# Fused attention and two MLP layers on one core: who splits the second layer's rows and when, how its weight units are spread over the first chunk, and who copies the last PSUM banks

### Which function is being tuned?

```python
# attention: batch 4, heads 8, seq 576, head_dim 64; block-causal mask of 64
scores = q @ k.T / sqrt(64); attn = softmax(masked scores); a = attn @ v
x = a as (2304 tokens, 512)
# first MLP (d_ff 2048)
h = x @ w_in;  g = h * tanh(softplus(h));  x2 = g @ w_out
# second MLP (d_ff 1536)
xn = x2 / sqrt(mean(x2 * x2) + 1e-6) * rms_g
out = (silu(xn @ w_gate) * (xn @ w_val)) @ w_out2
```

### What does the change do?

1. In the last chunk of the first MLP, `xn_high(0, 0)` on ACT is issued in step 6 straight behind `exp_h`, ahead of `g_high` and `inverse`; before, it was behind both. The low half of these rows is written by DVE in step 7 (`x_low`, line 837), no longer by POOL. In the chunks of the second MLP DVE writes it in step 9. POOL keeps only the squares.
2. The weight units are spread anew: unit 5 leaves step 6 and unit 6 leaves step 7; units 5, 6 and 7 are split between the two MLPs; steps 0 to 4 of the first chunk take four units each (8 to 27), step 5 takes 28 to 30, step 6 takes 31, step 8 takes 32 and 33, step 9 takes 34 and 35, steps 7, 10 and 11 none.
3. At the end PE raises a semaphore for each finished bank. ACT copies banks 4 and 5, DVE copies bank 6. SP stores the first and the third part, ACT issues the store of the second.
4. DVE's loop over the middle chunks holds two chunks a turn, since `x_low` needs the buffer's parity; POOL's loop holds one.

```diff
-        UNITS2_AT = ([], [], [0], [1], [2], [3], [4, 5], [6])
-        UNITS2_THEN = [[u for u in range(7 + 3 * f, 10 + 3 * f) if u < UNITS2] for f in range(F2)]
+        UNITS2_AT = ([], [], [0], [1], [2], [3], [4], [])
+        UNITS2_BETWEEN = [5, 6, 7]
+        UNITS2_THEN = [list(range(8 + 4 * f, 12 + 4 * f)) for f in range(5)] + \
+            [[28, 29, 30], [31], [], [32, 33], [34, 35], [], []]
@@ sync
-                for j in range(3):
+                for j in range(3) if c < CHUNKS - 1 else (0,):
                     sp.wait_ge(o_out, 3 * c + j + 1)
+                    sp.dma_start(out_rows(c, j), osb[j][:]).then_inc(o_stored[j], 16)
+            sp.wait_ge(o_last, 1)
+            sp.dma_start(out_rows(CHUNKS - 1, 2), osb[2][:]).then_inc(o_stored[2], 16)
@@ gpsimd
-            def x_low(c, n, par):
-                pool.wait_ge(xH_done, n + 1)
-                pool.tensor_tensor(xHL[par][:, 1], xraw[:], xHL[par][:, 0].bitcast(F32), ALU.subtract)\
-                    .then_inc(xL_done, 1)
@@ scalar, chunk1
                     exp_h(s, j)
+                    if last and j == 6:
+                        xn_high(0, 0)
                     if j >= 1 or not first:
                         g_high(s - 1, j - 1)
...
-                        if j == 6:
-                            xn_high(0, 0)
                         for u in UNITS2_AT[j]:
                             unit2_high(u)
...
             g_high(LAST - 1, J1 - 1)
+            for u in UNITS2_BETWEEN:
+                unit2_high(u)
@@ scalar, end
-            evacuate_out(CHUNKS - 1)
+            for j in range(2):
+                act.wait_ge(tile_done, j + 1)
+                act.wait_ge(o_stored[j], 16 * (CHUNKS - 1) + 1)
+                act.activation(alternate(osb[j][:]), ps[:, 4 + j].rearrange("p (n half) -> p n half", half=2), ACT.Copy)\
+                    .then_inc(o_out, 1)
+            act.wait_ge(o_out, 3 * CHUNKS - 1)
+            act.dma_start(out_rows(CHUNKS - 1, 1), osb[1][:]).then_inc(o_stored[1], 16)
@@ vector, chunk1
+                        if j == 7:
+                            x_low(CHUNKS, 0)
                         for u in UNITS2_AT[j]:
                             unit2_low(u)
...
             g_low(LAST - 1, J1 - 1)
+            for u in UNITS2_BETWEEN:
+                unit2_low(u)
@@ vector, chunk2
+                    if f == 9 and not last:
+                        x_low(CHUNKS + c + 1, 1 - par)
@@ vector, end
+            dve.wait_ge(tile_done, 3)
+            dve.wait_ge(o_stored[2], 16 * (CHUNKS - 1) + 1)
+            dve.tensor_copy(alternate(osb[2][:]), ps[:, 6].rearrange("p (n half) -> p n half", half=2)).then_inc(o_last, 1)
@@ tensor, out_product
+                    if final:
+                        mm.then_inc(tile_done, 1)
+                if not final:
+                    mm.then_inc(out_done, 1)
```

More of the change, by code:

```diff
@@ L246, in build @@
         o_out = sem("o_out")
+        tile_done = sem("tile_done")
+        o_last = sem("o_last")
         o_stored = [sem(f"o_stored{i}") for i in range(3)]
@@ L258, in unit_src, with out_rows @@
             return (w_gate, w_val)[kind][:, f * P:(f + 1) * P].rearrange("(t p) f -> p t f", p=P)
-        UNITS2_AT = ([], [], [0], [1], [2], [3], [4, 5], [6])
-        UNITS2_THEN = [[u for u in range(7 + 3 * f, 10 + 3 * f) if u < UNITS2] for f in range(F2)]
+        UNITS2_AT = ([], [], [0], [1], [2], [3], [4], [])
+        UNITS2_BETWEEN = [5, 6, 7]
+        UNITS2_THEN = [list(range(8 + 4 * f, 12 + 4 * f)) for f in range(5)] + \
+            [[28, 29, 30], [31], [], [32, 33], [34, 35], [], []]
+        def out_rows(c, j):
+            return out[c * N:(c + 1) * N].rearrange("(m j a) d -> j a m d", m=8, j=3)[j]
         def load_heads(eng, raw, src, g, signal):
@@ L384, in _ @@
                     load_x2(c + 1)
-                for j in range(3):
+                for j in range(3) if c < CHUNKS - 1 else (0,):
                     sp.wait_ge(o_out, 3 * c + j + 1)
-                    sp.dma_start(out[c * N:(c + 1) * N].rearrange("(m j a) d -> j a m d", m=8, j=3)[j], osb[j][:])\
-                        .then_inc(o_stored[j], 16)
+                    sp.dma_start(out_rows(c, j), osb[j][:]).then_inc(o_stored[j], 16)
+            sp.wait_ge(o_last, 1)
+            sp.dma_start(out_rows(CHUNKS - 1, 2), osb[2][:]).then_inc(o_stored[2], 16)
             for j in range(3):
@@ L467, in _ @@
                 square_part(0, t)
-            x_low(0, CHUNKS, 0)
-            def next_x2(c, par):
+            with pool.Fori(1, CHUNKS) as c:
                 for t in range(5):
                     square_part(c, t)
[L473 to L478, removed]
         @block.scalar
@@ L866, in _, with chunk2 @@
             g_low(LAST - 1, J1 - 1)
-            def chunk2(c, first=False, last=False):
+            for u in UNITS2_BETWEEN:
+                unit2_low(u)
+            def chunk2(c, par, first=False, last=False):
                 for f in range(F2):
@@ L888, in chunk2 @@
                             unit2_low(u)
[L890 to L893, removed]
+            chunk2(0, 0, first=True)
+            with dve.Fori(0, CHUNKS // 2 - 1) as i:
+                chunk2(2 * i + 1, 1)
+                chunk2(2 * i + 2, 0)
+            chunk2(CHUNKS - 1, 1, last=True)
+            dve.wait_ge(tile_done, 3)
+            dve.wait_ge(o_stored[2], 16 * (CHUNKS - 1) + 1)
+            dve.tensor_copy(alternate(osb[2][:]), ps[:, 6].rearrange("p (n half) -> p n half", half=2)).then_inc(o_last, 1)
         @block.tensor
@@ L1055, in gate_val, with out_product @@
                     mm.then_inc(signal, 1)
-            def out_product(t, c, f, first):
+            def out_product(t, c, f, first, final=False):
                 if first:
@@ L1072, in out_product @@
                                        start=f == 0 and n == 0, stop=f == F2 - 1 and n == 2, skip_group_check=True)
-                mm.then_inc(out_done, 1)
+                    if final:
+                        mm.then_inc(tile_done, 1)
+                if not final:
+                    mm.then_inc(out_done, 1)
             def chunk2(c, par, first=False, last=False):
@@ L1169, in _ @@
             out_product(CHUNKS * F2 - 2, CHUNKS - 1, F2 - 2, False)
-            out_product(CHUNKS * F2 - 1, CHUNKS - 1, F2 - 1, False)
+            out_product(CHUNKS * F2 - 1, CHUNKS - 1, F2 - 1, False, final=True)
 INPUTS = ["q", "k", "v", "moe_w_in", "moe_w_out", "moe2_w_gate", "moe2_w_val", "moe2_w_out", "moe2_rms_g"]
```

### What does the profiler show before the change?

One profiled execution on the slowest core, in us unless ns is written; L12 is line 12 of the kernel. 1 busy time (PEld: TensorE's weight loads), 2 busy tenths in 40 slices (PEclk: granted clock), 3 DMA queues, 4 the chain that ended last, 5 costly groups with the idle time before them and its releaser, 6 DMA issues.

```text
span 1029.7 us, 17005 instructions
## 1 busy us (share of the span) xinstructions
PE 1002.4 (97%) x6740; PEld 923.1 (90%) x6740; DVE 621.7 (60%) x939; ACT 415.3 (40%) x756; POOL 179.2 (17%) x149
## 2 busy tenths in 40 slices
PE   8999999989999999999999799899999999999997
PEld 5777676789999999999999699899999999999996
DVE  5888888778887788888979755622324124124111
ACT  4555455344444444435454345423224214214212
POOL 4455465200000000000500130120131031031000
PEclk9999999999999999999999899999999999999999
DMA  7566765211010010100021135120020010200101
GB/s 176 155 161 164 197 166 166 61 53 32 12 51 1 32 32 31 31 0 31 31 62 32 41 107 170 52 62 1 1 62 1 9 55 1 62 1 1 31 1 31
DMA packets 107573, 60.83 MB, mean 59 GB/s; under 512 B 63088, under 2 KB 98032, under 8 KB 107504
## 3 DMA queue, kind: packets, MB, share of 16 engines
q1 hardware_dynamic: 106304, 59.56, 20.5%
q10 hardware_dynamic: 1200, 0.30, 0.1%
HBM read 45.62 MB, written 14.22 MB: 58 GB/s over the span
## 4 chain that ended last, share of the span: by engine, by line
PE 91%; DVE 5%; issue 2%; ACT 1%; DMA 0%; ACTq 0%; DVEq 0%
PE ps L1053 26%; PE ps L1007 17%; PE ps L988 16%; PE ps L1071 13%; PE ps L958 4%; PE ps L951 4%; PE ps L945 4%; PE ps L933 2%; PE ps L965 1%; PE ps L1115 1%; PE ps L913 1%; PE ps L918 1%; PE ps L941 1%; DVE elementwise L785 1%; DVE elementwise L791 1%
## 5 line engine op out<-in xcount | busy, mean ns | idle before, releaser
L988 PE MATMUL ps<-xHL,w_in_slots 128*128 128x384 f32 x1152 | 197.5, 328 | 4.7 <-DVE elementwise L795 4.7
L988 PEld LDWEIGHTS ps<-xHL,w_in_slots 128*128 128x128 f32 x1152 | 189.8, 190 | 5.7 <-issue 4.5
L1007 PE MATMUL ps<-gHL,w_early 128*128 128x384 f32 x1008 | 173.8, 330 | 7.4 <-DVE gHL L799 7.4
L1007 PEld LDWEIGHTS ps<-gHL,w_early 128*128 128x128 f32 x1008 | 167.9, 192 | 7.7 <-DVE gHL L799 7.7
L1053 PE MATMUL ps<-xHL,w_in_slots 128*128 128x384 f32 x792 | 139.5, 326 | 1.8 <-DVE w_in_slots L806 1.2
L1053 PEld LDWEIGHTS ps<-xHL,w_in_slots 128*128 128x128 f32 x792 | 131.2, 189 | 4.3 <-DVE w_in_slots L806 1.5
L876 DVE TENSOR_TENSOR ub<-ps,silu 128x384 f32<-128x384 f32 x72 | 40.0, 556 | 150.9 <-PE ps L1053 132.1
L1053 PE MATMUL ps<-xHL,w_early 128*128 128x384 f32 x720 | 127.0, 326 | 0.0
L629 ACT ACTIVATE uHL<-ub 128x384 fp32r<-128x384 f32 x72 | 37.7, 523 | 214.0 <-PE ps L1071 185.5
L879 DVE TENSOR_TENSOR uHL<-ub,uHL 128x384 fp32r<-128x384 f32 x72 | 50.1, 695 | 117.0 <-ACT uHL L629 117.0
L1053 PEld LDWEIGHTS ps<-xHL,w_early 128*128 128x128 f32 x720 | 119.3, 189 | 1.5 <-issue 0.2
(11 more groups left out here) (118 smaller groups left out, 1444.9 us busy)
## 6 DMA issues: line engine op xcount, KB each, us to landing
stage<-in_moe_w_out SPq DMA_DIRECT2D x28, 256.0 KB, 3.0
xraw<-x_scratch SPq DMA_DIRECT2D x12, 384.0 KB, 4.1
x_scratch<-x2sb SPq DMA_DIRECT2D x6, 768.0 KB, 3.3
xraw<-x_scratch SPq DMA_DIRECT2D x6, 768.0 KB, 6.0
out_x<-osb SPq DMA_DIRECT2D x18, 256.0 KB, 3.0
raw_q<-in_q SPq DMA_DIRECT2D x32, 128.0 KB, 3.0
raw_v<-in_v SPq DMA_DIRECT2D x32, 128.0 KB, 2.4
stage<-in_moe_w_in SPq DMA_DIRECT2D x16, 256.0 KB, 3.2
```

What stands on the lines that cost most here:

```text
L988: mm = pe.matmul(ps[:, f % 4, 0:N], w[:, b, t], alternate(xHL[par][:, a, t]), start=n == 0, stop=n == 11, skip_group_check=True)
L1007: mm = pe.matmul(ps[:, 4 + t, 0:N], slot_of(f)[:, b, t * P:(t + 1) * P], alternate(gHL[f // 2 % 2][:, f % 2, a]), start=f == 0 and n == 0, ...
```

### How long did it take before?

| what | value |
|---|---|
| median of 3 runs | 1030.94 us |
| profiled execution, its own time | 1031.46 us |
| span of the profile | 1029.7 us |
| mean granted PE clock | 0.993 |
| PE busy | 1002.4 us (97%) |
| DVE busy | 621.7 us (60%) |
| ACT busy | 415.3 us (40%) |
| POOL busy | 179.2 us (17%) |

### Faster or slower?

Change in run time: -0.9%.

The changed kernel took 1022.17 us (median, 1020.1 to 1023.62), the kernel before 1031.1 us in the same job: ratio 0.991, 95% interval 0.9894 to 0.9926. That is the 1022.2 us forecast, and inside the range. The profiled execution was the slowest of the four, 1023.62 us with a span of 1021.8: 7.9 us under the span before. A later job with the same code gave 1024.28 us (ratio 0.9934, interval 0.992 to 0.9948).

A forecast was written before the change was run, and what follows sets the result against it. PE was taken to bound the kernel, nine tenths of its chain. Terms 4.8 + 3.3 - 0.7 + 1.3 = 8.7 us took the profiled 1031.46 to 1022.8, median 1022.2 us; range 1018.8 to 1026.0.

The forecast's parts named there:

- Handover: Between the two MLPs: `mish(46)` and PE's restart come 4.83 us sooner, leaving a 2.56 us gap; gain 4.8 us.
- `x_low` on DVE covered: Step 7 of the handover: DVE's added 1.75 us is hidden behind PE's work, with 0.4 us over.
- Clock kept: PE's restart at the handover: the clock stays full after the 2.56 us gap; gain 3.3 us, bounds none or all.
- the dated fall: Handover before the change: granted clock fell from full to half, 3.2 to 3.7 us into PE's long gap.
- The rival: Handover: the clock falls all the same in the 2.56 us gap, price 1.8 to 3.3 us; chance 0.18.
- Four units a step: Second MLP's first chunk: the fourth unit's staging paces steps, making PE 3.5 us late in three stalls.
- the loop: Second MLP's first chunk: `ub` to next `ub` through the staging tile takes 6.8 us, against PE's 5.85 us step.
- step 1 of the `ub` list: Second MLP's first chunk: `ub(1)` at 597.3 to `ub(2)` at 607.2, the 768 KB load freeing units 12 to 14 near 600.2.
- rival 2: Second MLP's first chunk: the fourth unit doesn't pace steps, most or all stalls vanish, 1018.7 to 1020.5 us; chance 0.17.
- Unit waits: Late in the second MLP's first chunk: PE's 1.6 and 1.2 us waits for weight units go; gain 2.8 us.
- Later chunks: Second MLP's later chunks: `x_low` on DVE costs nothing, and POOL's loss of work gains nothing.
- The end: After PE's last matmul: split copies and stores from two queues gain 1.3 us, bounds 0.9 and 2.05.

The follow-up runs named there:

- pool_low: Changed kernel with the first low half of the normalised rows back on POOL, `xn_high` still early: 1025.91 us, ratio 0.9953.
- late_copy: Changed kernel with `xn_high` back behind `inverse` in step 6, low half still on DVE: 1025.92 us, ratio 0.9948.
- early_high: Changed kernel with ACT's unit copies ahead of `g_high` and `inverse` in the last first-MLP chunk: 1020.81 us, ratio 0.9896.
- changed_again: The changed kernel's same code, measured once more in a later job: 1024.28 us, ratio 0.9934.
- three_units: Changed kernel with three weight units a step from unit 8 on, in place of four: 1021.39 us, ratio 0.991.
- sp_stores: Changed kernel with all three last stores issued by SP, none by ACT; copies still split over ACT and DVE: 1023.74 us, ratio 0.9921.
- pool_later: Changed kernel with the rows' low half back on POOL in the five later chunks only: 1023.72 us, ratio 0.9919.
- old_tail: Changed kernel with the earlier end: ACT copies all three last banks, SP issues the three stores: 1024.18 us, ratio 0.9932.
- units_and_order: Changed kernel with the edits of three_units and early_high together: 1018.05 us, ratio 0.9868.

### Why was the prediction right, and where its terms were not?

**Handover, 4.8 us: right.** A to R is 4.83 shorter, gap 2.57 for 2.56, `mish` 3.00 behind `g_low`. pool_low and late_copy each give a part back, so both holders were real. Wrong was the name of what is left, "the plain chain of DVE in one step": 1.44 us of it were a wait for ACT's copy of unit 4, and with the copies earlier (early_high) the gap is 0.86.

**`x_low` on DVE covered: right.** It took 1.75 us (L839). In the changed kernel L801 of step 7 starts at 586.97 and ends at 587.93 (587.8 forecast), and PE's `down_pair` follows at 590.17 without a wait; where the clock held (changed_again) too.

**Clock kept, 3.3 us: half wrong.** With the gap of 2.57 us, the clock fell in four profiles (changed, three_units, sp_stores, pool_later) and held in two (old_tail, changed_again), one of these being the same code as the first. I argued that PE restarts sooner than the dated fall began. That doesn't protect: here the fall came some 3.6 us after the gap's start, with PE already running. The measured gain of the 24 matmuls was 1.3 us (7.17 to 5.85), in the later job 3.0. My bounds were right, the single value was not a property of the kernel. It should have been priced as two cases of like weight, with 1.7 us between (5.85 for 4.17). The rival's chance of 0.18 was too low.

**Four units a step, minus 3.5 us of stalls: mechanism right, size over.** The starts of `ub` fit within 1 us each, and the loop from step 3 to 5 was 7.6 and 6.6 for 6.8. But PE lost 1.9 us, not 3.5. To see it, take R to M: 44.92 us without any stall at full clock (units_and_order), 46.60 with the slow restart (three_units). The changed kernel has 48.11, so 1.5 of stalls; where the clock held it was 46.62 (changed_again) and 46.36 (old_tail), 1.7 and 1.4. Behind M, up to f=9, come 0.2 to 0.4 more in each (27.63 without a stall). So the loss is 1.8 to 1.9 us at either clock, and the slow restart does not explain why it is small: it moved `ub` as well. The start of `ub` in step 5 lay 48.1 us behind R with the slow restart and 46.5 (changed_again) without. That the starts of `ub` fit the forecast in the first profile is therefore partly luck: with the clock held, as forecast, the last came 1.6 us sooner. The step that was mis-sized is step 1 of the `ub` list, 9.9 us, which took 9.25 and, in changed_again, 7.9. I let the 768 KB load hold units 12 to 14 until 600.2; ACT copied all three without a wait for a load, and waited only for unit 15. Part of rival 2, with its chance of 0.17, thus came in.

**Unit waits, 2.8 us: right, a little low.** They are gone, and M to f=9 is 2.9 shorter, 3.3 without the new stall in it (30.91 to 27.63, three_units). But four a step was not needed for it (three_units).

**Later chunks, nothing: right** (350 us in the view above).

**The end, 1.3 us: over.** Copy 1.04 us for 1.0, last store at 1.09 behind PE's end as worked out. The landing was mis-sized: from the start of the last store to the end of the span it took 4.77 us, where I had 3.63 plus 0.5 for sharing. T gave 0.6, below my lower bound of 0.9; in the later job 1.2. With one queue the same bytes had landed 0.2 to 0.8 us sooner after the first issue. Sharing the DMA engines, which I took from the Trainium skill (DMA: Bandwidth & Descriptors, "Issuing engines are not separate DMA queues"), doesn't by itself give that difference.

So the number was met partly by luck. In the first profile the clock gave 2.0 us less than forecast, the first chunk 2.1 more (stalls 1.6 smaller, unit waits 0.5 dearer), the end 0.7 less, and A lay 0.2 later: 7.9 us of span for 8.7. And that execution was 1.45 us above the median, where the forecast had taken over 0.5 from before; this brought the median back to 1022.2. In the later job the median was 2.1 us higher although the clock held in its profile. There A lay 1.2 us later than in the first, so a part arose before the change acts; the rest stays open.

### What carries over to other kernels?

Where a chain on one engine sets a stall, list who stands ahead of each of its operations in every engine's order, and move that into an idle slot of its own engine: the early unit copies brought 2.0 us more with no work changed, and spared the clock. A staging ring limits how many pieces a step can take: with three staging tiles, three units a step cost PE nothing, while the fourth had to be loaded behind the first split (issued 602.66, copied 605.50 in the changed kernel) and cost PE 1.9 us in all. For the last stores, space them and finish their banks sooner (T 5.60 to 4.42, one profile each); adding a queue is not enough.

### What did the runs show of the hardware that I had not expected?

The same 2.57 us of idle PE was followed by a drop of the clock in four profiles and by none in two, and the drop came 0.3 (three_units) to 1.4 us (pool_later) after PE had restarted, as worked out from the granted clock of half-us windows; gaps of 0.86 us never did it (0 of 4), gaps of 3.94 (late_copy) and 4.14 (pool_low) did. What decides between the two cases isn't shown. A DVE operation with one SBUF source (0.55 us alone) stood 2.3 us beside POOL, while one that read PSUM and one SBUF tile did not. Two 256 KB stores issued 0.37 us apart from two queues landed after 4.5 and 4.3 us, in one other profile of the same code after 3.9 and 3.7; on one queue, with 0.58 us between the last two, the last took 3.3. Why two queues land later isn't shown: only the spacing and the queue were varied.
